# Reordering the first group of a fused attention and MLP kernel, its norm accumulator and its first loads

## The diff under test

Four things are changed, all but one of them ahead of the second group.

- Group 0 and what precedes it: the last three `stage_aw` copies now stand behind `snap2` of group 0 (one of them behind its `relu`), the rounding of some forms and output weights moves forward or into group 1, and another unit is multiplied inside the group.
- One accumulator `ssum` for all squares instead of two with a fold; the second pair of the first group is squared into a buffer and added, and there are five buffers instead of four.
- The first two rows of K and Q are loaded one by one, behind 6 warm-up products in place of 8; x is loaded behind the first block of the input weights.
- The last quarter-width store goes out from ScalarE's queue.

```diff
-    NORM_AT, QINV_AT, TRANSPOSE_AT = 4, 9, 14
+    NORM_AT, QINV_AT, TRANSPOSE_AT = 3, 8, 14
-    WARM = 8
-    AW_FIRST = ((0, 0), (1, 0), None, (2, 0), (0, 1), (1, 1), (3, 0), (3, 1))
-    AW_INSIDE = (2, 1)
+    WARM = 6
+    AW_FIRST = ((0, 0), (1, 0), None, (2, 0), (0, 1), (1, 1), (3, 1), (2, 1))
+    AW_INSIDE = (3, 0)
...
+            for r in range(2):
+                load_rows(0, r, 1, 0, row_loaded[r])
+            load_rows(0, 2, 2, 0, pair_loaded[0][1])
...
-            load_x(0)
             for b in range(STEPS // 2):
+                if b == 1:
+                    load_x(0)
...
             round_wi1(0)
+            act.wait_ge(scored, 1)
+            nc.scalar.activation(raw[:, 0, :], score_ps[0], ACT.Copy).then_inc(raw_ready, 1)
             round_x(0, B11)
             round_x(0, B21)
...
+            nc.scalar.activation(table_t[:, 1:2], table_t[:, 1:2], ACT.Exp)
+            round_x(0, T1)
             round_wi1(1)
...
             copy_eT(0)
+            round_wi1(3)
             act.wait_ge(scored, 2)
             nc.scalar.activation(raw[:, 1, :], score_ps[1], ACT.Copy).then_inc(raw_ready, 1)
-            round_x(0, T1)
+            softmax_exp(1)
+            stage_aw(0, 0)
             round_x(0, T2)
+            copy_eT(1)
             round_x(0, T3)
-            softmax_exp(1)
-            copy_eT(1)
-            round_wi1(3)
-            stage_aw(0, 0)
             stage_aw(1, 0)
-            stage_aw(0, 1)
-            stage_aw(2, 0)
-            round_forms(0)
-            round_forms(1)
-            stage_aw(1, 1)
             round_x(0, B22)
             round_x(0, T4)
+            stage_aw(0, 1)
+            round_wo(0)
+            round_forms(0)
+            stage_aw(2, 0)
+            stage_aw(1, 1)
+            round_wo(1)
...
                 snap1(n, w)
-                for i in FIRST_WO_HI.get(n, ()):
-                    round_wo(i)
                 if n == 0:
-                    stage_aw(3, 0)
+                    round_forms(1)
...
                 snap5(n, w)
                 round_g(n, K11, w)
+                snap2(n, w)
                 if n == 0:
+                    stage_aw(3, 0)
                     stage_aw(2, 1)
-                    stage_aw(3, 1)
-                snap2(n, w)
-                if n in WO_AT:
-                    round_wo(WO_AT[n])
+                if n == 1:
+                    round_wo(2)
+                    round_forms(2)
+                    round_forms(3)
+                for i in WO_AT.get(n, ()):
+                    round_wo(i)
...
                     relu(n, K22, w)
+                    if n == 0:
+                        stage_aw(3, 1)
                     square(n, K22, w)
...
+            at = base(SPANS - 1)
+            act.wait_ge(out_ready, 4 * SPANS)
+            act.dma_start(outT[P:C, at + w // 2:at + w], out_t[:, 1, w // 2:w]).then_inc(out_stored, 16)
...
             rest_x(0, B11)
             softmax_max(0)
+            rest_wi1(1)
             add_x(0, T3)
-            rest_wi1(1)
+            rest_wi1(2)
+            rest_eT(0)
             softmax_inv(0)
-            rest_eT(0)
...
                 gate(n, K11, w)
                 if n == 0:
-                    rest_x(0, B22)
-                    rest_x(0, T4)
+                    rest_forms(1)
+                    rest_wo(0)
```

More of the change, by code:

```diff
@@ L36, in channel_attention_mlps @@
     SPLIT = 8
-    NORM_AT, QINV_AT, TRANSPOSE_AT = 4, 9, 14
-    SQUARES = tuple((c, r) for c in (1, 2) for r in (0, 2)) + (None,) + tuple((c, r) for c in range(3, LAST) for r in (0, 2)) + ((LAST, 0), (LAST, 2))
-    FOLD_4 = SQUARES.index((9, 0))
-    FOLD_2 = SQUARES.index((LAST, 2))
+    NORM_AT, QINV_AT, TRANSPOSE_AT = 3, 8, 14
+    SQUARES = ((0, 2),) + tuple((c, r) for c in (1, 2) for r in (0, 2)) + (None,) + tuple((c, r) for c in range(3, LAST) for r in (0, 2)) + ((LAST, 0), (LAST, 2))
     PAIRED = 3
-    WARM = 8
-    AW_FIRST = ((0, 0), (1, 0), None, (2, 0), (0, 1), (1, 1), (3, 0), (3, 1))
-    AW_INSIDE = (2, 1)
+    WARM = 6
+    AW_FIRST = ((0, 0), (1, 0), None, (2, 0), (0, 1), (1, 1), (3, 1), (2, 1))
+    AW_INSIDE = (3, 0)
     AW_ORDER = tuple(unit for unit in AW_FIRST if unit) + (AW_INSIDE,)
@@ L65, in channel_attention_mlps @@
     STAGES = 6
[L66 to L70, removed]
+    FORMS_AT = {**{n: 2 + n for n in range(2, 6)}, **{41 + g: STEPS + g for g in range(STEPS)}}
+    WO_AT = {2: (3,), 3: (4, 5), 4: (6, 7), **{42 + g: (STEPS + g,) for g in range(STEPS)}}
     def half(s):
@@ L88, in channel_attention_mlps @@
             wo1_raw = early[:, 48 * W:56 * W].rearrange("p (g f n) -> p g f n", g=STEPS, f=2)
-            sq = [early[:, a * W:a * W + CHUNK].rearrange("p (s r c) -> p s r c", s=2, r=GROUP) for a in (76, 58)]
-            sq = [buf[:, i] for buf in sq for i in range(2)]
-            ssum = early[:, 62 * W:66 * W].rearrange("p (s r c) -> p s r c", s=2, r=GROUP)
+            sq = [early[:, a * W:(a + 2) * W].rearrange("p (r c) -> p r c", c=C) for a in (76, 78, 58, 60, 64)]
+            ssum = early[:, 62 * W:64 * W].rearrange("p (s r c) -> p s r c", s=2, r=2)
             early_stage = [early[:, a * W:(a + 2) * W].rearrange("p (j n) -> p j n", j=8) for a in (44, 46, 56)]
@@ L110, in channel_attention_mlps @@
         expd = work[:, 13 * W:14 * W].rearrange("p (m c) -> p m c", m=CB)
-        diag = work[:, 14 * W:14 * W + C].rearrange("p (m c) -> p m c", m=CB)
+        diag = work[:, 14 * W:14 * W + C]
         raw = work[:, 15 * W:16 * W].rearrange("p (m c) -> p m c", m=CB)
@@ L148, in channel_attention_mlps @@
         pair_loaded = [[sem(f"pair_loaded{c}{i}") for i in range(GROUP // 2)] for c in range(PAIRED)]
+        row_loaded = [sem(f"row_loaded{i}") for i in range(2)]
         rest_loaded = sem("rest_loaded")
@@ L253, in store @@
                     sp.dma_start(dst[m * P:(m + 1) * P, base(s):base(s) + n], out_t[:, m, 0:n]).then_inc(out_stored, 16)
-            for c in range(PAIRED):
+            for r in range(2):
+                load_rows(0, r, 1, 0, row_loaded[r])
+            load_rows(0, 2, 2, 0, pair_loaded[0][1])
+            for c in range(1, PAIRED):
                 for i in range(GROUP // 2):
-                    for side in range(2 if c > 0 else 1):
+                    for side in range(2):
                         load_rows(c, 2 * i, 2, side, pair_loaded[c][i])
@@ L302, in _ @@
             sp.dma_start(outT[0:P, at:at + w], out_t[:, 0, 0:w]).then_inc(out_stored, 16)
[L303 to L306, removed]
+            sp.wait_ge(out_ready, 4 * (SPANS - 1) + 3)
+            sp.dma_start(outT[P:C, at:at + w // 2], out_t[:, 1, 0:w // 2]).then_inc(out_stored, 16)
             sp.wait_ge(out_stored, 32 * (SPANS - 1) + 16 * 5)
@@ L437, in _ @@
             q_rows = q[0:ROWS * P, :].rearrange("(p r) c -> p r c", p=P)
-            for i in range(GROUP // 2):
-                rows = slice(2 * i, 2 * i + 2)
-                act.dma_start(chunks[0][:, 1, rows, :], q_rows[:, rows, :]).then_inc(pair_loaded[0][i], 16)
+            for r in range(2):
+                act.dma_start(chunks[0][:, 1, r:r + 1, :], q_rows[:, r:r + 1, :]).then_inc(row_loaded[r], 16)
+            act.dma_start(chunks[0][:, 1, 2:4, :], q_rows[:, 2:4, :]).then_inc(pair_loaded[0][1], 16)
             act.wait_ge(table_t_set, 1)
             nc.scalar.activation(table_t[:, 0:1], table_t[:, 0:1], ACT.Sqrt)
[L443 to L446, removed]
+            for r in range(2):
+                act.wait_ge(row_loaded[r], 32)
+            nc.scalar.activation(ssum, chunks[0][:, :, 0:2], ACT.Square).then_inc(sums_begun, 1)
             for i, item in enumerate(SQUARES):
-                wait(act, square_added, i - 3)
-                to = sq[i % 4]
+                wait(act, square_added, i - len(sq) + 1)
+                to = sq[i % len(sq)]
                 if item is None:
@@ L463, in _ @@
             round_wi1(0)
+            act.wait_ge(scored, 1)
+            nc.scalar.activation(raw[:, 0, :], score_ps[0], ACT.Copy).then_inc(raw_ready, 1)
             round_x(0, B11)
             round_x(0, B21)
-            act.wait_ge(scored, 1)
-            nc.scalar.activation(raw[:, 0, :], score_ps[0], ACT.Copy).then_inc(raw_ready, 1)
             act.wait_ge(normsq_ready, 1)
             nc.scalar.activation(root[:, :], normsq_ps, ACT.Sqrt).then_inc(root_ready, 1)
+            nc.scalar.activation(table_t[:, 1:2], table_t[:, 1:2], ACT.Exp)
+            round_x(0, T1)
             round_wi1(1)
-            nc.scalar.activation(table_t[:, 1:2], table_t[:, 1:2], ACT.Exp)
             round_wi1(2)
@@ L542, in _ @@
                     relu(n, K22, w)
+                    if n == 0:
+                        stage_aw(3, 1)
                     square(n, K22, w)
-                    if n > 0 and n in FIRST_FORMS:
-                        round_forms(FIRST_FORMS[n])
                     round_g(n, K22, w)
-                    if n == 0:
-                        round_forms(FIRST_FORMS[n])
```

(78 more changed lines are left out.)

## The program it belongs to

```python
def _attn_ref(q, k, v, tau):                  # q, k, v: 1 x 6080 x 256
    qn = q / (np.linalg.norm(q, axis=1, keepdims=True) + 1e-06)
    kn = k / (np.linalg.norm(k, axis=1, keepdims=True) + 1e-06)
    s = kn.transpose(0, 2, 1) @ qn / tau
    s = s - s.max(-1, keepdims=True)
    a = np.exp(s)
    a /= a.sum(-1, keepdims=True) + 1e-09
    return (v @ a).astype(np.float32)

def _moe_ref(x, w_in, w_out):                 # w_in: 256 x 2048, w_out: 2048 x 256
    r = np.maximum(x @ w_in, 0.0)
    return ((r * r) @ w_out).astype(np.float32)

def _moe2_ref(x, w_in, w_out):
    h = x @ w_in
    g = h * np.clip(h + 3.0, 0.0, 6.0) / 6.0
    return (g @ w_out).astype(np.float32)
```

## The kernel as it stood

| what | value |
|---|---|
| median of 3 runs | 1047.57 us (1046.57 to 1048.17) |
| the profiled execution's own time | 1046.84 us |
| its span | 1045.0 us |
| busy: TensorE, VectorE, ScalarE | 1037.0, 784.1, 726.5 us |
| score products begin | 4.96 us |
| first `up` of group 0 begins | 59.92 us |
| first `up` of group 1 begins | 70.20 us |
| mean granted TensorE clock | 0.998 |
| granted clock from 65 to 70 us | 0.68 |

### Profiler output for the unedited kernel

The page is one execution under the profiler, slowest core; times in us unless marked ns, Lnnn a source line. Parts: engine busy times, 40 slices in busy tenths (PEclk is TensorE's granted clock), DMA queues, the critical chain, the costliest instruction groups (busy, mean ns, idle before and its releaser), DMA issues.

```text
span 1045.0 us, 13693 instructions
## 1 busy us (share of the span) xinstructions
PE 1037.0 (99%) x4592; PEld 861.1 (82%) x4592; DVE 784.1 (75%) x1238; ACT 726.5 (70%) x1278; POOL 0.9 (0%) x8
## 2 busy tenths in 40 slices
PE   9999999999999999999999999999999999999998
PEld 8878888888888888888887888888888888888887
DVE  5988877667667666758988877877877877876765
ACT  6788687767667667768878667667757666665654
POOL 0000000000000000000000000000000000000000
PEclk9999999999999999999999999999999999999999
DMA  9910020101101101101231101011011010000101
GB/s 352 327 40 1 1 73 9 41 1 41 41 1 41 38 1 41 61 1 51 61 100 50 32 10 41 1 41 41 1 41 41 1 38 17 25 1 1 41 1 39
DMA packets 21862, 46.63 MB, mean 45 GB/s; under 512 B 1824, under 2 KB 11040, under 8 KB 21792
## 3 DMA queue, kind: packets, MB, share of 16 engines
q1 hardware_dynamic: 21504, 45.23, 12.2%
q10 hardware_dynamic: 288, 0.52, 0.1%
HBM read 33.29 MB, written 12.45 MB: 44 GB/s over the span
## 4 chain that ended last, share of the span: by engine, by line
PE 92%; DVE 2%; ACT 2%; DMA 2%; SPq 1%; issue 1%; ACTq 0%; DVEq 0%
PE sums L937 16%; PE sums L938 16%; PE sums L939 16%; PE bank_x L912 8%; PE bank_x L913 8%; PE bank_x L914 8%; PE bank_y L913 4%; PE bank_y L912 4%; PE bank_y L914 4%; PE bank_z L912 2%; PE bank_z L914 2%; PE bank_z L913 2%; DMA early<-q 2%; SPq L223 1%; DVE early L713 1%
## 5 line engine op out<-in xcount | busy, mean ns | idle before, releaser
L689 DVE SCALAR_TENSOR_TENSOR g_lo<-work,g_hi 128x512 fp32r<-128x512 f32 (+1 forms) x384 | 261.6, 682 | 51.9 <-ACT g_hi L425 45.8
L937 PE MATMUL sums<-g_hi,wo_hi 128*128 128x512 f32 (+1 forms) x768 | 297.8, 388 | 0.0
L938 PE MATMUL sums<-g_lo,wo_hi 128*128 128x512 f32 (+1 forms) x768 | 297.7, 388 | 0.0
L939 PE MATMUL sums<-g_hi,wo_lo 128*128 128x512 f32 (+1 forms) x768 | 297.6, 388 | 0.0
L414 ACT ACTIVATE work<-work 128x512 f32<-128x512 f32 (+1 forms) x192 | 120.5, 628 | 236.7 <-DVE work L665 190.2
L425 ACT ACTIVATE g_hi<-work 128x512 fp32r<-128x512 f32 (+1 forms) x384 | 235.6, 625 | 24.9 <-DVE work L683 13.0
L937 PEld LDWEIGHTS sums<-g_hi,wo_hi 128*128 128x128 f32 x768 | 144.2, 188 | 29.7 <-DVE g_lo L689 0.5
L939 PEld LDWEIGHTS sums<-g_hi,wo_lo 128*128 128x128 f32 x768 | 144.2, 188 | 28.7
L938 PEld LDWEIGHTS sums<-g_lo,wo_hi 128*128 128x128 f32 x768 | 144.2, 188 | 28.6
L665 DVE TENSOR_TENSOR work<-bank_x,work 128x512 f32<-128x512 f32 (+1 forms) x96 | 65.7, 684 | 91.6 <-PE bank_x L914 54.4
L683 DVE SCALAR_TENSOR_TENSOR work<-work 128x512 f32<-128x512 f32 (+1 forms) x144 | 98.3, 683 | 10.4 <-ACT work L414 0.9
(11 more groups left out here) (146 smaller groups left out, 1355.7 us busy)
## 6 DMA issues: line engine op xcount, KB each, us to landing
work<-vT SPq DMA_DIRECT2D x5, 1024.0 KB, 5.1
yT<-work SPq DMA_DIRECT2D x10, 512.0 KB, 2.9
work<-yT SPq DMA_DIRECT2D x5, 1024.0 KB, 5.3
outT<-work SPq DMA_DIRECT2D x10, 512.0 KB, 2.6
early<-k SPq DMA_DIRECT2D x8, 512.0 KB, 12.5
early<-q SPq DMA_DIRECT2D x8, 512.0 KB, 14.3
work<-w_in SPq DMA_DIRECT2D x4, 512.0 KB, 11.5
early<-w_out SPq DMA_DIRECT2D x4, 512.0 KB, 11.5
```

Of the source, the lines that this page charges most:

```text
L689: nc.vector.scalar_tensor_tensor(out=g_lo[:, kk, 0:w], in0=gate_t[:, kk, 0:w], scalar=(1.0 if n < HALF_N else 1.0 / 6.0), in1=g_hi[:, kk, ...
L937: nc.tensor.matmul(out, w_hi, a_hi, start=first, stop=False)
L938: nc.tensor.matmul(out, w_hi, a_lo, start=False, stop=False)
L939: ins = nc.tensor.matmul(out, w_lo, a_hi, start=False, stop=final)
```

## Timing with the edit

New time over old: 0.996, so close to no change.

The kernel after took 1043.12 us (median of 6 runs, 1042.27 to 1043.46) against 1047.01 us of the kernel before in the same runs: a ratio of 0.996 (95% interval 0.9947 to 0.9973), 3.9 us less. The profiled execution took 1043.37 us, with a span of 1041.6 us against 1045.0.

What follows compares the result with a forecast made beforehand. The prediction took the kernel as bound by TensorE from first product to last, idling long only inside the first group. Sum: 3.9 + 0.3 + 0.1 - 1.0 = 3.3 us less, so 1044.3 us, range 1042.4 to 1046.8.

Steps and rivals of the forecast that it cites:

- the main term: Group 0, third stretch of bank_x: with the snapshot ahead of the copies, wait and slow products both go, 3.9 us.
- the slow stretch costs 1.7 us beside the wait: Group 0, behind the 2.21 us wait: nine products take 3.75 us, 2.05 at the later pitch; 1.7 us to be saved.
- a danger: ScalarE's moved copies hold back the second group's first snapshot by over 2 us; about 1049 us; slower given 0.05.
- I take 1.0 us of new, shorter waits off: Second group: ScalarE's work is moved, not removed, and three pairs of copies precede its first snapshot; 1.0 us lost.
- The start: Score products ahead of the first group begin sooner: 0.5 us, half perhaps lost again, counted as 0.3 us gained.
- Half the bytes land sooner: First loads: score products wait 0.31 us behind a load until 4.96 us; six warm-up products would end near 4.0.

## Looking back

### Why the prediction was right

The forecast was 1044.3 us (3.3 less, range 1042.4 to 1046.8); 3.9 us less were measured, 1043.12 us. The direction and the mechanism of the main term hold. But three terms were wrong and one was missing; the errors went both ways and nearly cancelled, so that the number came this close is in part luck.

- **The main cause, as forecast: ScalarE's second snapshot in group 0 no longer stands behind copies of partial products.** Before, TensorE waited 2.21 us for it. With this line alone moved, the kernel before went from 1046.89 to 1044.82 us; with it put back alone, the kernel after went from 1043.12 to 1045.07 us. That is 2 us of the 3.9, from both sides, and the rows agree on the first side: groups 0 and 1 went from 20.87 to 18.83 us. The second side mixes two cases: with the snapshot put back, four of eleven executions kept the full clock and were 0.9 us over the kernel after, and seven with a lower mean clock were 2.5 us over it. It was forecast to start near 63.8 us; it started at 64.16, and TensorE went on at 64.80.

- **The slow stretch was over-priced: the step "the slow stretch costs 1.7 us beside the wait" failed.** Nine products at half pace (granted clock 0.50 from 67.5 to 70 us, the lower of its two levels, 1.2 GHz) did cost 1.7 us where they stood:

```profile
67.50:70.00 2.50, 2.50 (x7) 1.89 (x7) 2.08 (x6) 1.33 (x3) 0.00 (x0) 0.50 0.42 170
```

But ScalarE was behind with its other work, and most of that time would otherwise have been a wait for it in the next group. A run of the kernel before with only its first loads and warm-up products changed had the same 2.21 us wait and, in its profile, no slow stretch; there group 1 waited 0.68 us for its second snapshot, against 0.15 in the kernel before. These are the two lines, the kernel before first:

```profile
76.66 0.50 PE L912 MATMUL bank_x<-even_hi,fa_hi 128*128 128x512 f32 x1 [0.15 <-ACT work L397]
77.17 0.50 PE L919 MATMUL bank_x<-even_hi,fa_hi 128*128 128x512 f32 x1 [0.68 <-ACT work L401]
```

Groups 0 and 1 took 20.49 us without the slow stretch and 20.87 with it: it cost 0.38 us net. The times of the kernel before say the same: 23 of its 42 executions beside the experiments had a mean granted clock of 0.998, as in its profile, and took only 0.1 to 0.2 us more by the medians than the 19 at 1.000. Where the next group has no such wait, the price comes near the forecast: in the kernel after with the snapshot alone put back, group 1 took 10.28 us in the profile, and the seven executions at 0.998 took 1.6 us more than the four at 1.000. With only the first loads and warm-up products changed in the kernel before, it was 1.2 us (seven and four executions), more than the rows explain; why stays open.

Nor was the slow stretch a sure follower of the wait. In the three kernels with a wait of 2.20 or 2.21 us, 37 of 64 executions had the mean of 0.998; in the five whose wait there was 1.32 us or less, none of 38. The mean doesn't tell where the clock fell; the one profile at 0.998 has it behind this wait. The Trainium skill ("TensorE: Matmul & The Clock Gate", Part 1: The HAM clock gate) says of the rise at a kernel's start that the window in which activity is watched runs freely and isn't reset when the kernel starts, and that the point of the change varies for that reason. That the fall varies from execution to execution fits this; no run here shows that the reason is the same.

- **The other half of the gain came from the other moves in groups 0 and 1, which I had counted only as a danger: the step "I take 1.0 us of new, shorter waits off" failed too.** With the snapshot alone moved the two groups took 18.83 us, after the whole change 17.02. With the snapshot alone, group 1 waits 0.70 us for its own second snapshot; in that order two roundings of output weights stand ahead of it, and the change puts them behind it. That this is what took the wait away is read from the order and wasn't tried. The 1.0 us taken off for new waits came to less: group 1 took 10.25 us where an undisturbed group takes 10.20. Which of these moves gives how much of the 1.81 us wasn't tried singly.

- **Missing: groups 6 and 7.** They took 10.57 and 10.96 us before and 10.20 each after, 1.13 us in all. In group 7 VectorE made six pieces of the next x ahead of an addition that TensorE waits for; the change puts three of them behind it, and with all six in front again it took 10.97 us. (This move, `X_BEFORE = 3`, lies far behind the second group; the shortened diff and the list of changes leave it out.) What shortened group 6 wasn't tried.

- **The start had the wrong sign.** "Half the bytes land sooner" was true: the first score product began at 3.89 us, not 4.96. But the load of the next two rows of Q came in 6.6 us after its issue, against 3.6 to 4.3 us for the two first pairs before, and the ninth product began at 8.33 us, behind a wait of 1.42 us for that load. With only single rows and 6 warm-up products taken over, the kernel before took 1.2 us more (1047.87 against 1046.65), and with the pairs and 8 warm-up products put back, the kernel after started group 0 1.18 us sooner and took 1040.47 us, 2.65 less. I forecast a gain of 0.3 us; it is a loss of about 1 us.

By rows and medians: 2.0 (snapshot) + 1.8 (other moves of groups 0 and 1) + 1.1 (groups 6 and 7) - 0.9 (start) = 4.0 us, against 3.9 measured. The start is the loose term: group 0 began at 60.30 to 61.61 us in the four profiled kernels with single rows and at 60.09 to 60.93 in the four with pairs, and 0.59 us apart in the two profiles of before and after, so the closeness of this sum proves little. What of the 2.65 us that the pairs gained goes beyond about 1.2 us at the start is not settled; a late load in group 49, 1.0 us in one profile and not in the other, is a likely part of it.

### What to carry to other kernels

Where one engine feeds the bound one in program order, look at what stands ahead of the instruction that the bound engine waits for, and move behind it all that is needed later; then look at the same place in the next group, because the wait likes to move there. Price a slow or idle stretch by what the other engines do meanwhile: if they are behind, most of it is their time already (0.38 us net of 1.7 in the kernel before), and if they are not, it can count in full (1.6 us between the executions of the kernel after with the snapshot put back, by their mean clocks). One profiled execution need not stand for the others. A first product that starts sooner is worth nothing by itself; look for the product from which the engine never stops again.

### What the runs showed of the hardware

- With the first rows loaded singly, loading was slower once it was under way: 182 to 252 GB/s from 4 to 6 us (by stretches of 1 us) in the four profiled kernels with them, against 395 to 410 in the four with pairs. Which of it, the 1 KB pieces (512 more packets under 2 KB in the first 12 us) or the added issues ahead of the third row, wasn't tried apart. In all four TensorE then waited for the third row of Q, 0.57 to 1.69 us. A rule of the Trainium skill ("DMA: Bandwidth & Descriptors", Specifications) asks for transfers of at least 512 bytes for full rate; these have 1 KB and were still slower, so that rule alone would not have warned.
- Products of ones by ones, of which each shows as two records, took 0.24 us per record among the first warm-up products (12 in 2.93 us) and 0.13 us inside group 0 (8 in 1.05 us). In the kernel after the first score products, behind 6 warm-up products, started 0.43 us apart (3.89, 4.32, 4.74), later 0.22 (158 in 34.97 us). When the pace rises differs: the first eight records took 3.02 us there and 2.07 us in the kernel before with the same 6 warm-up products and loads. The granted clock reads 1.00 in both stretches, so at the very start the pitch tells more than that column.
- Waits of 2.20 and 2.21 us were followed by the lower clock in one profile of three, and, by the mean granted clock, in 37 of 64 executions of these three kernels; where the wait was 1.32 us or less, in none of 38.
